# Where layer 2's first rows and weights are loaded and split, in a two-layer MLP behind attention on one core

## What was changed

In the last iteration of SP's loop x2's first tile is loaded ahead of the stores of tile 6, once tile 5's stores are done. ScalarE splits it at f = 3 of slot 7, ahead of that step's activation, and VectorE after that step's `hidden_lo`. `W2_LAG` is 4. At the border to layer 2, ScalarE runs the softplus parts of f = 0, one weight and the parts of f = 1 ahead of tile 7's output copy, and VectorE takes each leftover weight behind the softplus split of its step. The functions `load_x2` and `split_x2` are moved up in the file, unchanged.

```diff
-        W2_LAG = 2
+        W2_LAG = 4
...
+                    if T == TILES - 1:
+
+                        sp.wait_ge(x_ready, KC * (TILES - 1))
+                        sp.wait_ge(ys_stored, 16 * KC * (TILES - 2))
+                        load_x2(0)
                     output_store(T - 1)
...
-            sp.wait_ge(x_ready, KC * (TILES - 1))
-            sp.wait_ge(ys_stored, 16 * KC * (TILES - 1))
-            load_x2(0)
             for f in range(FC):
                 sp.wait_ge(g_free, FC * (TILES - 1) + f + 1)
                 weight_load(sp, f, w2)
...
                 for f in range(FC):
+                    if T == TILES - 1 and f == 3:
+                        split_x2(0)
                     if f:
                         hidden_act(a, T, f)
...
             slot(TILES - 1)
-            split_x2(0)
             softplus_parts(0, 0)
+            weight_hi(a, FC - W2_LAG, 1)
+            softplus_parts(0, 1)
             output_copy(a, TILES - 1)
             for i in range(TILES2):
-                for f in range(1, FC):
+                for f in range(2 if i == 0 else 1, FC):
                     softplus_parts(i, f)
                     if i == 0 and f <= W2_LAG:
                         weight_hi(a, FC - W2_LAG + f - 1, 1)
...
                 for s in range(FC):
                     hidden_lo(dve, T, s)
+                    if T == TILES - 1 and s == 3:
+                        split_x2(0)
...
-            split_x2(0)
             softplus_split(0, 0)
             for i in range(TILES2):
                 for f in range(1, FC):
+                    softplus_split(i, f)
                     if i == 0 and f <= W2_LAG:
                         weight_lo(dve, FC - W2_LAG + f - 1, 1, w_lo_dve)
-                    softplus_split(i, f)
```

More of the change, by code:

```diff
@@ L711, in pair_load_v, with load_x2 @@
                 sp.dma_start(vg[:], v_grp[n // KC, n % KC]).then_inc(v_grp_loaded, 16)
+            def load_x2(i):
+                sp.dma_start(x2_raw[:], x2_dram[:, :, i * NT2:i * NT2 + NT2]).then_inc(x2_loaded, 16)
             def output_store(T):
@@ L770, in _ @@
                     local_load_qk(T + 3)
-            def load_x2(i):
-                sp.dma_start(x2_raw[:], x2_dram[:, :, i * NT2:i * NT2 + NT2]).then_inc(x2_loaded, 16)
             def store_y2(i):
@@ L877, in _, with split_x2 @@
             hidden_act(a, 0, 0)
+            def split_x2(i):
+                a.wait_ge(x2_loaded, 16 * (i + 1))
+                if i:
+                    a.wait_ge(h2_ready, FC * i)
+                for kc in range(KC):
+                    nc.scalar.activation(x2_hi[:, kc], x2_raw[:, kc], ACT.Copy).then_inc(x2h_ready, 1)
             def slot(T):
@@ L912, in _ @@
                 output_copy(a, T)
[L914 to L919, removed]
             def softplus_parts(i, f):
@@ L984, in _, with split_x2 @@
             score_sum(dve, 1, 4)
+            def split_x2(i):
+                for kc in range(KC):
+                    dve.wait_ge(x2h_ready, KC * i + kc + 1)
+                    nc.vector.tensor_tensor(x2_lo[:, kc], x2_raw[:, kc], x2_hi[:, kc].bitcast(F32),
+                                            ALU.subtract).then_inc(x2_ready, 1)
             def slot(T):
@@ L1076, in _ @@
                 slot(T)
[L1078 to L1082, removed]
             def softplus_split(i, f):
```

## The computation

```python
out_attn = softmax_attention(q_pooled, k_pooled, v_pooled) repeated 4x + windowed_attention(q, k, v)
x = out_attn.transpose(0, 2, 1, 3).reshape(B * S, H * D)     # 2304 x 512
h = np.maximum(x @ w_in, 0.0); x = h * h @ w_out             # layer 1: 512 -> 2048 -> 512
h = x @ w2_in
g = np.maximum(h, 0.0) + np.log1p(np.exp(-np.abs(h)))        # layer 2
return g @ w2_out                                            # 2304 x 512
```

## The kernel as it stood

| | |
|---|---|
| time, median of 3 runs | 946.6 us (942.06 to 947.65) |
| profiled execution | 948.02 us, its span 946.1 us |
| TensorE busy | 902.5 us (95%) |
| VectorE busy | 606.3 us (64%) |
| ScalarE busy | 441.7 us (47%) |
| GpSimd busy | 321.4 us (34%) |
| TensorE share of the chain that ended last | 83% |

### Profiler output for the unedited kernel

How to read it: one execution, slowest core, us unless ns; L and a number is a source line. 1 busy time by engine, 2 the same in 40 slices (tenths; PEclk the granted TensorE clock), 3 DMA queues, 4 the chain that set the end, 5 groups by cost and what they waited for, 6 DMA issues and landing times.

```text
span 946.1 us, 14913 instructions
## 1 busy us (share of the span) xinstructions
PE 902.5 (95%) x5767; PEld 841.2 (89%) x5767; DVE 606.3 (64%) x1069; ACT 441.7 (47%) x1077; POOL 321.4 (34%) x147
## 2 busy tenths in 40 slices
PE   7968779999999999999999799999999999999998
PEld 5768779999999999999989689899899998999997
DVE  2576756767667665655234477777776777777765
ACT  3557445463545545554456633533533534434433
POOL 2578967858596685857100000000000000000000
PEclk9979989999999999999999899999999999999999
DMA  9833204142312223100055310100200200100000
GB/s 246 294 139 130 80 1 143 68 130 80 131 59 89 76 68 105 43 26 1 2 170 155 112 37 1 43 26 1 67 1 1 68 1 1 67 1 1 34 1 34
DMA packets 24130, 64.56 MB, mean 68 GB/s; under 512 B 2454, under 2 KB 9622, under 8 KB 24060
## 3 DMA queue, kind: packets, MB, share of 16 engines
q1 hardware_dynamic: 24060, 63.62, 20.8%
HBM read 54.17 MB, written 9.44 MB: 67 GB/s over the span
## 4 chain that ended last, share of the span: by engine, by line
PE 83%; POOL 7%; DMA 3%; DVE 3%; issue 2%; ACT 1%; SPq 0%; POOLq 0%; ACTq 0%; DVEq 0%
PE bank L1172 21%; PE bank L1186 21%; PE bank L614 18%; PE bank L645 18%; POOL prod L373 3%; POOL w_lo L674 2%; POOL prod L419 2%; DMA vg<-in_v_grp 1%; DMA w_raw<-in_w 1%; PE bank L251 1%; PE bank L515 1%; PE bank L580 1%; PE bank L440 1%; PE bank L562 1%; DVE w_lo L674 1%
## 5 line engine op out<-in xcount | busy, mean ns | idle before, releaser
L614 PE MATMUL bank<-x_hi,w_hi 128*128 128x288 f32 x512 | 159.0, 311 | 14.0 <-DVE g_lo L634 6.5
L419 POOL TENSOR_TENSOR prod<-sc,vt 128x1344 f32<-128x1344 f32 x42 | 134.0, 3206 | 75.8 <-DVE sc L407 68.0
L614 PE MATMUL bank<-x_lo,w_hi 128*128 128x288 f32 x512 | 153.2, 299 | 0.0
L614 PE MATMUL bank<-x_hi,w_lo 128*128 128x288 f32 x512 | 153.1, 299 | 0.0
L645 PE MATMUL bank<-g_hi,w_hi 128*128 128x288 f32 x512 | 151.6, 296 | 0.0
L645 PE MATMUL bank<-g_hi,w_lo 128*128 128x288 f32 x512 | 151.5, 296 | 0.0
L645 PE MATMUL bank<-g_lo,w_hi 128*128 128x288 f32 x512 | 151.3, 296 | 0.0
L634 DVE TENSOR_TENSOR g_lo<-bank,g_hi 128x288 fp32r<-128x288 f32 x128 | 58.4, 456 | 142.2 <-ACT g_hi L629 142.1
L373 POOL TENSOR_TENSOR prod<-qt,kt 128x1344 f32<-128x1344 f32 x42 | 130.5, 3112 | 48.4 <-DVE sc L380 25.8
L926 ACT ACTIVATE sp_abs<-bank 128x384 f32<-128x384 f32 x96 | 47.1, 490 | 200.7 <-PE bank L1172 200.6
L1172 PE MATMUL bank<-x_hi,w_hi 128*128 128x384 f32 x384 | 130.6, 340 | 8.5 <-DVE x_lo L1081 6.4
(11 more groups left out here) (101 smaller groups left out, 1617.8 us busy)
## 6 DMA issues: line engine op xcount, KB each, us to landing
w_raw<-in_w SPq DMA_DIRECT2D x32, 512.0 KB, 5.0
kt<-in_k_loc SPq DMA_DIRECT2D x7, 960.0 KB, 4.9
vt<-in_v_loc SPq DMA_DIRECT2D x7, 960.0 KB, 4.7
kg<-in_k_grp SPq DMA_DIRECT2D x16, 288.0 KB, 3.8
qg<-in_q_grp SPq DMA_DIRECT2D x16, 288.0 KB, 3.1
vg<-in_v_grp SPq DMA_DIRECT2D x16, 288.0 KB
x_scratch<-ys SPq DMA_DIRECT2D x32, 144.0 KB, 3.4
x_raw<-x_scratch SPq DMA_DIRECT2D x6, 768.0 KB, 4.9
```

The source lines that it names most:

```text
L419: nc.gpsimd.tensor_tensor(dst, pb, win, ALU.mult).then_inc(prod_ready[m % 2], 1)
L614: last = nc.tensor.matmul(h_ps[f % 2][:, 0:NT], w[:, f, wc], x[:, T % 2, kc], start=(kc == 0 and i == 0), stop=(kc == KC - 1 and i == 2))
```

## Expected

TensorE was taken as the bound, losing 12.0 us to pauses and 5.3 us to clock around the border to layer 2. Removing all 17.3 us gave 930.7 us profiled, 929.3 us median; the forecast was 929.5 us, range 925 to 934.

## On the chip

Faster: a run takes 1.6% less time than it did.

| | before | changed |
|---|---|---|
| median | 944.8 us (942.1 to 947.7, 4 runs) | 931.7 us (926.7 to 932.8, 4 runs) |
| ratio of the times, 95% interval | | 0.984 (0.9805 to 0.9875) |
| profiled execution | 948.02 us, span 946.1 | 932.09 us, span 930.2 |
| TensorE busy | 902.5 us (95%) | 898.6 us (97%) |
| TensorE share of the chain | 83% | 86% |

The changed kernel is faster: by the ratio 15.1 us (11.8 to 18.4), by the two medians 13.1 us. The forecast was 929.5 us, in a range from 925 to 934.

The account below looks back on a forecast made before the run.

Parts of the forecast that it names:

- What bounds the kernel: TensorE is the bound; between in(1) of the last slot and in2(4) it loses 17.3 us to pauses and low clock.
- x2's load and splits: Load ahead of tile 6's stores, splits at f = 3: removes 6.4 us ahead of in2(0) and 1.7 us of clock.
- The sum: Seven losses in the last slot and at the border, -17.3 us together, nothing added: 930.7 us profiled, 929.3 us median.
- The lag: Layer 2's weights in the last slot are wanted two steps later, which removes 1.9, 1.8 and 1.6 us.
- The limit of 3.6 us: In the last slot at lag 2, a weight landing later than 3.6 us after out(f) stops TensorE.
- The border's order: At the border to layer 2, reordering ScalarE and VectorE removes in2(3)'s 2.1 us pause and its 1.8 us of clock.
- The clock terms: Low TensorE clock behind pauses at in(5), in2(0) and in2(3): 1.8, 1.7 and 1.8 us, 5.3 us in all, removed.
- The scatter: The three runs before differ by 5.6 us, about the size of the clock's 5.3 us; what remains has no such term.
- The new short wait: Rival: a new short pause at the border (output copy, bank of f = 0 or VectorE's pairs), 933 us, chance 0.10.
- weights that stay late: Rival: the lag doesn't help in the last slot, 5.3 us stay and only the border is mended, 934.6 us, chance 0.05.
- a load without effect: Rival: x2 no earlier at in2(0), 8.1 us stay, 937.4 us; chance 0.03, with other ways to stay within 1%.
- ScalarE was never behind it: Slower rival: ScalarE at f = 3 holds everything behind x2's late landing, 956 us or more, chance 0.02.

Follow-up runs that it names:

- run 1: Kernel before with only W2_LAG raised from 2 to 4: stretch from in(1) of slot 7 to in2(4) 71.12 us, median 934.4 us, ratio 0.992.
- run 7: Changed kernel with both splits of x2 back behind slot 7, load early and lag 4 kept: stretch 68.75 us, median 934.1 us, ratio to before 0.990.
- run 2: Changed kernel with W2_LAG back at 2: stretch 67.30 us, median 935.3 us, ratio to before 0.9893.
- run 8: Changed kernel with W2_LAG at 3: stretch 63.67 us, median 928.4 us, ratio to before 0.9855.
- runs 5 and 6: Changed kernel with only ScalarE's, then only VectorE's border order put back: stretches 63.66 and 63.67 us, times 932.6 and 928.9 us (1 run each).
- changed again: Changed kernel profiled once more, nothing altered: stretch 63.67 us, time 928.4 us (1 run).
- run 3: Changed kernel with x2's load back behind the stores of tile 6, splits still at f = 3: stretch 65.08 us, median 932.4 us, ratio to before 0.9867.
- run 12: Changed kernel with idle copies on ScalarE ahead of single activations in slots 3 to 7 (9, 10, 8, 12, 10, 11 copies), to pause TensorE; no kernel time given.

## Afterwards

### Why the prediction held, and where it did not

*What bounds the kernel.* Right. The changed kernel loses nothing in the stretch: 63.66 us against 63.6 worked out, and in2(4) comes 17.3 us earlier after in(1) than in the profile of before. The due time given for it, 534 to 535 us, was passed (535.54), since in(1) started at 471.88 instead of 470.51.

*x2's load and splits.* Right in what they remove. The prediction had them cost nothing at f = 3 with 0.2 us of cover to TensorE's own event; the row shows 0.36 us. The sum put the whole 6.4 us under this head. The runs show that two things share it: late splits alone make 3.3 us of pause (runs 1 and 7), and the other 3.1 came from weight 13 at lag 2 ahead of them, since with the lag alone (run 1) they are gone, and with early splits at lag 2 (run 2) in2(0) doesn't wait at all.

*The lag.* Right. The limit of 3.6 us for a landing at lag 2 held in run 2 where the chain behind the landing was the one it was worked out from: 3.96 and 3.90 us cost some 0.4 us each. It did not where something else stood in that chain: 3.20 us stopped TensorE ahead of in(5), with the split of x2 in between. A lag of 3 costs nothing in run 8. The 5.46 us of weight 0 was x2's load beside it (3.20 us without), which the prediction named and did not price.

*The border's order.* Right that it removes the 2.1 us, and no engine took its place. The prediction said that both edits take something out of the way; runs 5 and 6 show that one is enough.

*The clock terms: the step that was mis-sized.* I took 1.8 + 1.7 + 1.8 = 5.3 us as a fixed part of the loss and subtracted it from the median too. Two of the three stand behind pauses of 1.94 and 2.13 us, which are draws. In the second profile of before those two cost nothing, and the stretch loses 14.6 us. The two profiles' mean, 16.0 us, is near the 15.1 us of the ratio. So the 17.3 us of the profile in hand was the higher of two draws, and a gain to be taken from the median should have been nearer 16. Whether that is why 929.5 was 2.2 us low is not shown. The profiled execution of the changed kernel won the whole 17.3 us in the stretch and still took 932.09 us, not the 930.7 of the sum, since its in(1) came 1.4 us later. And the eleven times of the kernels whose profiles lose nothing in the stretch (changed, changed again, runs 5, 6 and 8) lie between 926.5 and 937.4 us, with their median at 928.9. The 2.2 us are within that scatter, and that 929.5 came so near is in part luck.

*The scatter.* Wrong in its cause. I read the 5.6 us between the runs of before as the clock terms and expected little to remain. The changed kernel has no such term and still scatters by 6.1 us. The trace shows where: in(1) starts between 465.3 and 476.1 us over the twelve executions of the table, while from 200 to 460 us TensorE is busy throughout at clock 1.00 in each, and from in2(4) to the end each takes 394.8 us. The scatter comes from the first 200 us, with the attention of the first tiles. TensorE's stretch from 100 to 150 us, of run 2 (in(1) at 476.1) and of the changed kernel again (468.0):

```profile
100.00:150.00 50.00, 38.07 (x258) 0.86 0.13 43
```

```profile
100.00:150.00 50.00, 41.51 (x313) 0.93 0.27 93
```

These 50 us are not all of it: the first profile of before has TensorE busy for 41.48 of them, as the changed kernel again has, and its in(1) is 2.4 us later. What makes one execution slower there was not tried and stays open.

*The rivals.* None came about, and two were priced too high. The new short wait had three places: the output copy ended 0.9 us ahead of out2(0) (0.5 us worked out), the bank of f = 0 and VectorE's pairs held nothing up. The weights were on time, the load was early, and ScalarE was never behind it. For weights that stay late I had 5.3 us, and run 2 lost 3.6; for a load without effect 8.1 us, and a late load alone cost 1.4 (run 3), late splits 5.1 (run 7).

### What to carry to other kernels

Work out from the trace when each group of the bound engine is due, and how long the chain from a transfer's landing to that group takes: the difference is the latency that may be, and it told here to a few tenths which landing stops the engine. It holds only while that chain stays the same: an instruction put into it takes its time off the latency. When several edits mend one border, find out which alone is enough: a pause made by two orders on two engines goes with either. Do not take the clock lost behind a pause of one profile for a constant; profile the kernel twice before subtracting it.

### What the runs showed of the hardware

The same pause of 2.1 us, on the same instruction, left TensorE's clock at its upper level in two executions and took it down in two others, for some 1.7 us of time. Up to 1.62 us no pause of seven cost any clock, from 2.28 us on each of ten did. After the pause of 2.95 us of run 12 the low clock held for 6 us of full work (a stretch of 2 us each, the last with the return):

```profile
467.10:469.10 2.00, 2.00 (x8) 0.50 0.00 0
469.10:471.10 2.00, 2.00 (x11) 0.50 0.00 0
471.10:473.10 2.00, 2.00 (x10) 0.50 0.15 16
473.10:475.10 2.00, 2.00 (x16) 0.96 0.91 297
```

That is 3.1 us of time, the most of all. After the pauses of 3.30 us it was gone after 4 us and cost 1.7 us, and the four pauses of 4.53 to 6.63 us cost 1.5 to 2.2 us (the clock missing over the 6 us behind each), so here the clock's price didn't grow with the pause.

The first weight load of slot 7 (512 KB) landed after 3.2 to 3.7 us in ten executions, and after 5.3 to 5.5 us in the four in which the load of x2 (768 KB) was issued 0.7 us ahead of it on the same queue.
